# Windowed attention and a real 2D transform on one core: attention stage with one copy of v, row sums out of the values' matmuls, and a new order of the stage's work

## The chip, the cores and the metric

The kernel runs on one core of a Trainium2 chip. A core has five engines with an instruction list each: TensorE (PE in the profile; PEld is its weight loads), VectorE (DVE), ScalarE (ACT), GpSimd (POOL) and SyncE (SP), which here only issues transfers. The lists run independently and wait for one another by semaphores. The metric is the device time of one launch in microseconds, the median of the runs.

## The reference

What is computed, cut to what matters:

```python
# B, H, S, D = 4, 8, 576, 64
scores = (q @ k.T) / 8                                   # per batch and head
attn = softmax over keys with 0 <= row - key < 64        # window 64
x = (attn @ v), heads side by side                       # (4, 576, 512)
X = fft(fft(x, axis=1), axis=2)
u = x + real(X)
un = (u - mean) / sqrt(var + 1e-6)                       # over the 512 channels
x = u + relu(un @ w_ch1) @ w_ch2                         # 512 -> 2048 -> 512
x = x + token mixing of x                                # 576 -> 256 -> 576
out = x + relu(x @ w_ch1') @ w_ch2'                      # 512 -> 1536 -> 512
```

## The kernel before, in words

All sums are fp32. The large products are made of three passes over rounded parts (high x high, low x high, high x low: lines L591 to L593, on TensorE), so each operand is split into a high part (a copy on ScalarE that rounds) and a low part (a subtraction on VectorE).

**The stages.** Attention and transform together run batch by batch and end at about 218 us; then come the first MLP (its first matmul is the product unh, w1h), the token mixing and the second MLP, some 780 us whose lists stay as they are, but for the place of GpSimd's weight splits and the banks of the last transform. In the attention a batch has 5 tiles, t = 0 to 4, which I count through the batches as n = 0 to 19. Tiles 0 and 1 are 128 natural rows, tile 2 is 65 rows in the middle, tiles 3 and 4 are 128 mirrored rows (row S - r beside row r), because the transform folds x by its symmetry: even sum and odd difference of natural and mirrored tiles (GpSimd's `even` L501/L503, VectorE's `odd` L1077/L1079; the 65-row end by `fold_end`, L1089/L1090 on VectorE).

**One tile of attention.** TensorE transposes q and k (`transpose_qk`, L611, 4 matmuls each, into banks 2 and 3 of PSUM); ScalarE copies them to qT or qR and kT (L876 to L885). `scores` (L633) multiplies them, two heads side by side and 64 rows of queries each against 128 keys, into banks 0 and 1. VectorE adds the mask (L1051) and takes the row maximum (L1054); ScalarE takes the exponentials head by head (L891) and reads the row sum from an accumulator after each. TensorE transposes the probabilities (`transpose_probs`, L646, again into banks 2 and 3), ScalarE copies them to pT (L900), and `values` (L659) multiplies by v into bank 4: for each head two matmuls of 128 rows (keys) x 64 columns (queries), the two into the two column halves of the array; in tile 2 one matmul of 128 x 65. VectorE divides by the row sum (`normalise`, L1061, L1063, L1067) and writes the tile of x.

**v.** A group of 64 queries needs 128 consecutive keys, so v lies in the chip's memory nine times per batch, in overlapping windows of 128 rows (`A_KEYS`, `load_v`, L331). Two windows are cut by the edges of the sequence: one has 64 rows, the last has 127.

**The transform.** For batch b - 1, while batch b is in its attention: ScalarE rounds the folded x (`eo_high`, L912 for the end and L914), VectorE takes its low part (L1099), TensorE runs five sequence transforms `seq` (two with the tile t = 2, two with t = 3, the first with t = 1), their results are split (`y_high` L920, `y_low` L1104), and three channel transforms `channels` follow. ScalarE copies the sine part (`z_sine`, L925); VectorE forms cosine part minus and plus sine part (L1116, L1117) and adds the first to the natural tiles of x (L1119, L1120), GpSimd the second to the mirrored ones (`add_mirror`, L511, L512). SyncE stores the natural tiles (`store_u`, L336), GpSimd scatters the mirrored ones (L516).

**What sets the order.** Each engine's list is written out by hand, a loop over the tiles. TensorE, tile n: scores of n + 1, transposed probabilities of n, values of n - 1, q and k transposes of n + 3, with transforms between them. ScalarE: `copy_probs` of n, `probs` of n + 1. SyncE issues in one list q and k (`load_qk`, L322), v, the transform's tables (`seq_raw`, `ch_raw`, L358, L359, behind all v loads of the first batch) and the weights. GpSimd splits the tables as they come, then two weight tiles (`split`, L482, L484), then folds.

## Time and profile before

| | us |
|---|---|
| median of 3 runs | 1010.23 (1003.53 to 1010.29) |
| profiled execution, its own time | 1000.11 |
| its span in the trace | 998.3 |
| granted clock, mean of the span | 0.972 |
| TensorE busy | 928.0 (93%) |
| VectorE busy | 335.3 (34%) |
| ScalarE busy | 241.4 (24%) |
| GpSimd busy | 171.4 (17%) |

The span is what the trace covers of the profiled execution; the rest of its own time lies around it. The shares are means over the whole span, of which the attention and the transform are only the first 218 us; the granted clock is TensorE's, as a share of 2.4 GHz. In rows with a matmul, 64*128 is the array's rows by columns in use, then come the partitions and elements of the result, and an fp32 matmul stands as two records (a tile's 16 values matmuls are x32).

### The profile page before, as it was taken

The numbers are of one execution on the slowest core, as the hardware profiler recorded it, in microseconds if no ns is written. First come the engines' busy times: TensorE is split into PE (matmuls) and PEld (weight loads), VectorE is DVE, ScalarE is ACT, GpSimd is POOL, SyncE is SP. The second block draws the span as 40 slices with busy tenths as digits, with TensorE's granted clock in tenths as the row PEclk, the third lists the DMA queues.
The fourth block names the chain that finished last, engine by engine and source line by source line (L and its number), as shares of the span: only waits on it lengthen the run. The fifth ranks groups of instructions, "written<-read, shape, count | busy, mean of one in ns | idle before, by whom it ended". The sixth has DMA issues, their size and how long they took to land.

```text
span 998.3 us, 14854 instructions
## 1 busy us (share of the span) xinstructions
PE 928.0 (93%) x5744; PEld 828.5 (83%) x5744; DVE 335.3 (34%) x592; ACT 241.4 (24%) x688; POOL 171.4 (17%) x184
## 2 busy tenths in 40 slices
PE   5639798599999999999999999999999999999997
PEld 4528686589999899999999999888999999999996
DVE  2536768772422222222223222453121212121211
ACT  5717675421111111111111111221111111111110
POOL 0081513369620000000000089100000000000000
PEclk9869897899999999999999999999999999999999
DMA  9595652560110010010000344574010101010000
GB/s 204 137 232 109 159 132 58 160 209 25 48 64 1 1 63 0 0 63 0 35 29 1 116 127 148 181 252 147 1 64 1 64 0 57 6 34 29 32 1 32
DMA packets 112832, 75.39 MB, mean 76 GB/s; under 512 B 75336, under 2 KB 90376, under 8 KB 112780
## 3 DMA queue, kind: packets, MB, share of 16 engines
q1 hardware_dynamic: 112140, 72.58, 26.3%
q0 software_dynamic: 640, 2.10, 0.5%
q8 instruction: 36, 0.59, 0.3%
q14 instruction: 16, 0.13, 0.0%
HBM read 55.78 MB, written 18.88 MB: 75 GB/s over the span
## 4 chain that ended last, share of the span: by engine, by line
PE 82%; DVE 5%; SPq 5%; issue 3%; DMA 3%; ACT 1%; DVEq 0%
PE ps L591 26%; PE ps L593 25%; PE ps L592 25%; SPq L331 2%; PE ps L747 2%; PE ps L633 2%; SPq L322 1%; PE ps L611 1%; PE ps L659 1%; DMA yd<-x_out 1%; DMA k_in<-in_k 1%; DMA u_out<-yd 1%; PE ps L646 1%; DVE sc L1051 1%; DMA ubE<-u_out 1%
## 5 line engine op out<-in xcount | busy, mean ns | idle before, releaser
L1240 DVE SCALAR_TENSOR_TENSOR hl<-ps,hh 128x384 fp32r<-128x384 f32 x168 | 93.6, 557 | 451.8 <-ACT hh L981 451.8
L591 PE MATMUL ps<-unh,w1h 128*128 128x384 f32 x672 | 228.8, 341 | 0.1
L593 PE MATMUL ps<-unh,w1l 128*128 128x384 f32 x672 | 226.4, 337 | 0.0
L592 PE MATMUL ps<-unl,w1h 128*128 128x384 f32 x672 | 225.5, 336 | 0.0
L981 ACT ACTIVATE hh<-ps 128x384 fp32r<-128x384 f32 x168 | 82.7, 492 | 539.3 <-PE ps L593 539.3
L593 PE MATMUL ps<-w2h,hl 128*128 128x512 f32 x504 | 199.2, 395 | 0.0
L592 PE MATMUL ps<-w2l,hh 128*128 128x512 f32 x504 | 198.9, 395 | 0.0
L591 PE MATMUL ps<-w2h,hh 128*128 128x512 f32 x504 | 195.9, 389 | 0.0
L591 PEld LDWEIGHTS ps<-unh,w1h 128*128 128x128 f32 x672 | 126.3, 188 | 6.3 <-DVE unl L1175 0.6
L592 PEld LDWEIGHTS ps<-unl,w1h 128*128 128x128 f32 x672 | 126.3, 188 | 5.4
L593 PEld LDWEIGHTS ps<-unh,w1l 128*128 128x128 f32 x672 | 126.0, 188 | 0.0
L593 PEld LDWEIGHTS ps<-w2h,hl 128*128 128x128 f32 x504 | 94.5, 187 | 20.1
L592 PEld LDWEIGHTS ps<-w2l,hh 128*128 128x128 f32 x504 | 94.5, 187 | 16.3
L591 PEld LDWEIGHTS ps<-w2h,hh 128*128 128x128 f32 x504 | 94.7, 188 | 15.4
L482 POOL CAST w1h<-w_raw 128x512 fp32r<-128x512 f32 x28 | 17.3, 619 | 297.9 <-DMA w_raw<-in_moe_w_ch 297.8
L891 ACT ACTIVATE sc<-sc,smax 128x128 f32<-128x128 f32 (+1 forms) x160 | 62.0, 393 | 2.3 <-DVE smax L1054 2.2
L1175 DVE TENSOR_TENSOR unl<-ps,unh 128x512 fp32r<-128x512 f32 x36 | 24.9, 691 | 63.6 <-ACT unh L847 63.6
L611 PE MATMUL ps<-ident,q_in 128*128 128x128 f32 (+1 forms) x80 | 15.3, 325 | 27.7 <-issue 16.2
L847 ACT CAST unh<-ps 128x512 fp32r<-128x512 f32 x36 | 21.1, 586 | 73.9 <-PE ps L747 73.9
L591 PE MATMUL ps<-chh,yh 128*128 128x258 f32 (+5 forms) x60 | 20.2, 337 | 18.1 <-DVE tq L1117 18.1
L1051 DVE TENSOR_TENSOR sc<-ps,mask 128x1024 f32<-128x1024 f32 (+1 forms) x20 | 24.4, 1220 | 36.2 <-PE ps L633 36.1
L484 POOL TENSOR_TENSOR w1l<-w_raw,w1h 128x512 fp32r<-128x512 f32 x28 | 36.1, 1289 | 2.2
(117 smaller groups left out, 952.5 us busy)
## 6 DMA issues: line engine op xcount, KB each, us to landing
v_in<-in_v SPq DMA_DIRECT2D x28, 256.0 KB, 5.0
w_raw<-in_moe_w_ch SPq DMA_DIRECT2D x28, 256.0 KB, 4.2
xt<-x_out SPq DMA_DIRECT2D x20, 256.0 KB, 3.3
ub<-u_mid SPq DMA_DIRECT2D x6, 768.0 KB, 4.5
x_out<-ub SPq DMA_DIRECT2D x6, 768.0 KB, 3.5
q_in<-in_q SPq DMA_DIRECT2D x16, 256.0 KB, 5.0
k_in<-in_k SPq DMA_DIRECT2D x16, 256.0 KB, 5.3
w_raw<-in_moe_w_ch SPq DMA_DIRECT2D x4, 1024.0 KB, 7.1
```

Source lines behind the costliest of these rows:

```text
L331: sp.dma_start(v_in[key][lo - key:hi - key, :].rearrange("p (h d) -> p h d", d=D), v[b, :, lo:hi, :].rearrange("h s d -> s h d")).then_inc ...
L484: pool.tensor_tensor(lo, raw, hi.bitcast(F32), ALU.subtract).then_inc(done, 1)
L591: mm(out_, lhs[0], rhs[0], start=first, stop=False)
L592: mm(out_, lhs[0], rhs[1], start=False, stop=False)
L593: return mm(out_, lhs[1], rhs[0], start=False, stop=last)
L611: last = nc.tensor.transpose(ps[:, 2 + half, P * pair:P * pair + rows], src[0:rows, t, 2 * pair:2 * pair + 2, :].rearrange("s h d -> s (h ...
L847: act.copy(unh[slot][:, :, P * s_:P * s_ + P], ps[:, bank, :].rearrange("p (a b) -> p a b", b=P))\
L891: last = act.activation(sc[0:rows, n % 2, g, :], sc[0:rows, n % 2, g, :], ACT.Exp, bias=smax[0:rows, n % 4, g:g + 1], accum_out=rsum[0:row ...
L981: act.activation(hh_[:, j % 2, :], ps[:, j % 4, 0:BLK], ACT.Relu).then_inc(m["h_hi"], 1)
L1051: tt(sc[0:rows, i, :, :], ps[0:rows, 0:2, :].rearrange("p a (g b) -> p (a g) b", b=P), m_, ALU.add)\
L1175: tt(unl[slot][:, :, P * s_:P * s_ + P], ps[:, bank, :].rearrange("p (a b) -> p a b", b=P), unh[slot][:, :, P * s_:P * s_ + P].bitcast(F32 ...
L1240: nc.vector.scalar_tensor_tensor(hl_[:, j % 2, :], ps[:, j % 4, 0:BLK], 0.0, hh_[:, j % 2, :].bitcast(F32), ALU.max, ALU.subtract)\
```

## The change

**Data.** v is loaded once per batch into one tile of [128, 5, 8, 65], 64 rows further than before so that four loads have 128 rows and the last two 48 and 15; its first row goes to the end of the last slot (`load_v_first`). The 65th column of each head is set to one, so the 65th column of a values matmul is the row sum; the exponentials no longer read the accumulator, and `normalise` adds the epsilon to the sums in PSUM. Keys are counted in chunks of 64 (`A_CHUNK`); where the first chunk is odd, the two halves of the keys stand in reverse order in scores and mask.

**values.** For a head now one matmul of 128 rows x 64 columns (the pair of chunks that lies in one v tile), one of 64 x 64 and, after all heads have had these, a third of 64 x 64 for the other chunk, accumulated; the third ones wait for the first sixteen (`newer_half`). Tile 2 has two of 64 x 65. They go to banks 3 and 4.

**Banks and order.** q and k transposes share bank 2 (each waits for the other's copy) and run 4 tiles ahead; the transposed probabilities go to banks 0 and 1, where the scores are. `values` of n - 1 moves ahead of the transposed probabilities of n. Channel transforms move to t = 4, and t = 0 and 1 of the batch after. ScalarE's copies move accordingly. `fold_end` goes from VectorE to GpSimd and ScalarE's `eo_high` of the end waits for it there. VectorE's `softmax` is cut in two (`masked`, `maximum`) and `add_dft` too: the sums with the sine part (`combine`, the lines of L1116 and L1117) stand between these. GpSimd splits the weights later. SyncE has the new v loads, and stores of the 65-row tile as 64 and 1. The arithmetic of the transform and the MLPs stays.

The diff cut to its core, first the data, SyncE and GpSimd:

```diff
-A_KEYS = ((-WIN, 0), (WIN, 2 * WIN), (193,), (321, 257), (449, 385))
+A_CHUNK = ((-1, 0), (1, 2), (3,), (5, 4), (7, 6))
...
-        v_in = {key: sb(f"v_in{n}", [P, C], F32, at) for n, (key, at) in enumerate(at_kb.items())}
+        v_in = sb("v_in", [P, NT, H, D + 1], F32, 120)
...
-                need(sp, att_ready, n - NT + 1)
-                for key in A_KEYS[t]:
-                    lo, hi = max(key, 0), min(key + P, S)
-                    sp.dma_start(v_in[key][lo - key:hi - key, :].rearrange("p (h d) -> p h d", d=D),
-                                 v[b, :, lo:hi, :].rearrange("h s d -> s h d")).then_inc(v_set[t], 16)
+                need(sp, att_ready, min(n - NT + 2, (b - 1) * NT + NT))
+                lo = P * t + 1
+                for at, rows in ((0, P),) if t < NT - 1 else ((0, 48), (48, 15)):
+                    sp.dma_start(v_in[at:at + rows, t, :, 0:D],
+                                 v[b, :, lo + at:lo + at + rows, :].rearrange("h s d -> s h d")).then_inc(v_set[t], 16)
+
+            def load_v_first(b):
+                need(sp, att_ready, (b - 1) * NT + 1)
+                sp.dma_start(v_in[P - 1:P, NT - 1, :, 0:D], v[b, :, 0:1, :].rearrange("h s d -> s h d")).then_inc(v_first, 16)
...
                 split(ch_raw[:, c, :], chh[:, c, :], chl[:, c, :], tables_ready)
-            split_w1(0, NF1 // 4, NF1 // 4)
-            split_w1(1, NF1 // 4, NF1 // 4)
             pool.wait_ge(mirror_set, 16)
...
-                even(b, 1)
...
+                if t == 4:
+                    fold_end(b)
+                    even(b, 1)
```

TensorE:

```diff
+            def transpose_qk(n, half):
...
+                src, done = ((q_in, q_flipped), (k_in, k_flipped))[half]
+                if half == 0:
+                    pe.wait_ge(qk_in[t], 32 * (b + 1))
+                    need(pe, k_copied, n)
+                else:
+                    need(pe, q_copied, n + 1)
+                stand_alone(pe)
+                for pair in range(H // 2):
+                    last = nc.tensor.transpose(ps[:, 2, P * pair:P * pair + rows],
...
-                pe.wait_ge(k_copied, n + 1)
+                pe.wait_ge(k_copied, n + 2 if t < 2 else n + 1)
+                need(pe, pT_copied, 2 * (n - 1))
...
+                            at = WIN + WIN * i + 1
+                            rhs = kT[part, pair, at:at + P].rearrange("p (a c) -> p a c", a=2)
+                            last = mm(ps[to, r, P * pair:P * pair + P].rearrange("p (a c) -> p a c", a=2), lhs,
+                                      rhs[:, ::-1, :] if i % 2 else rhs, start=True, stop=True)
...
-                for half, copied in enumerate((q_copied, k_copied)):
-                    pe.wait_ge(copied, min(n + 3, TILES))
-                    if n + 3 > TILES:
-                        pe.wait_ge(pT_copied, 2 * n - 1 + half)
-                    stand_alone(pe)
+                pe.wait_ge(scores_masked, min(n + 2, TILES))
...
-                        last = nc.tensor.transpose(ps[:, 2 + half, P * g:P * g + rows],
+                        last = nc.tensor.transpose(ps[:, half, P * g:P * g + rows],
...
+                def part(g, blk, rows, v_tile, start, stop):
+                    head = 2 * (g % 4) + g // 4
+                    to = slice(0, 65) if t == 2 else slice(WIN * blk, WIN * blk + WIN)
+                    return mm(ps[to, 3 + g // 4, (D + 1) * (g % 4):(D + 1) * (g % 4 + 1)],
+                              pT[rows, n % 2, g, to], v_in[rows, v_tile, head, :], start=start, stop=stop,
+                              skip_group_check=blk == 0)
...
-                    head = 2 * (g % 4) + g // 4
-                    for blk, key in enumerate(A_KEYS[t]):
-                        to = slice(0, 65) if t == 2 else slice(WIN * blk, WIN * blk + WIN)
-                        last = mm(ps[to, 4, D * head:D * head + D], pT[:, n % 2, g, to], v_in[key][:, D * head:D * head + D],
-                                  start=True, stop=True)
+                    if t != 2:
+                        part(g, 1, slice(0, P), A_CHUNK[t][1] // 2, True, True)
+                    last = part(g, 0, slice(0, WIN), (A_CHUNK[t][0] + 1) // 2, g % 4 == 0, False)
+                last.then_inc(newer_half, 1)
+                pe.wait_ge(newer_half, n + 1)
+                for g in range(H):
+                    last = part(g, 0, slice(WIN, P), (A_CHUNK[t][0] // 2) % NT, False, True)
...
-                scores(n + 1)
+                if n + 1 < TILES:
+                    scores(n + 1)
+                if n >= 1:
+                    values(n - 1)
...
-                if t == 4 and b >= 1:
-                    channels(b - 1, 0)
                 transpose_probs(n)
-                if n >= 1:
-                    values(n - 1)
+                if n + 4 < TILES:
+                    transpose_qk(n + 4, 0)
                 if t == 0 and b >= 2:
+                    channels(b - 2, 1)
+                if t == 1 and b >= 2:
                     channels(b - 2, 2)
...
-                if t == 4 and b >= 1:
-                    channels(b - 1, 1)
-                if n + 3 < TILES:
-                    transpose_qk(n + 3)
-            transpose_probs(TILES - 1)
-            values(TILES - 2)
+                if t == 4 and b >= 1 and b < LAST:
+                    channels(b - 1, 0)
+                if n + 4 < TILES:
+                    transpose_qk(n + 4, 1)
```

ScalarE and VectorE:

```diff
                     last = act.activation(sc[0:rows, n % 2, g, :], sc[0:rows, n % 2, g, :], ACT.Exp,
-                                          bias=smax[0:rows, n % 4, g:g + 1], accum_out=rsum[0:rows, n % 4, g:g + 1])
+                                          bias=smax[0:rows, n % 4, g:g + 1])
...
+                else:
+                    act.wait_ge(end_folded, b + 1)
...
-                dve.wait_ge(probs_ready, n + 1)
-                nc.vector.tensor_scalar(r, r, SUM_EPS, None, ALU.add).then_inc(row_sum, 1)
+                rows = A_ROWS[t]
+                dve.wait_ge(att_ready, n + 1)
+                o = ps[0:rows, 3:5, 0:4 * (D + 1)].rearrange("p a (g d) -> p a g d", d=D + 1)
+                r = rsum[0:rows, n % 4, :].rearrange("p (a g) -> p a g", a=2)
+                nc.vector.tensor_scalar(r, o[:, :, :, D], SUM_EPS, None, ALU.add).then_inc(row_sum, 1)
...
+                tt(xs[b % 2][0:rows, t, :].rearrange("p (g a d) -> p a g d", a=2, d=D), o[:, :, :, 0:D],
+                   r.unsqueeze(3).broadcast_to([rows, 2, 4, D]), ALU.mult).then_inc(xs_ready, 1)
...
+                masked(n + 1)
+                if t < 3 and b >= 2:
+                    combine(b - 2, t)
+                maximum(n + 1)
...
-                softmax(n + 1)
...
             eo_low(LAST, 1)
+            combine(LAST - 1, 0)
             normalise(TILES - 1)
             odd(LAST, 0)
             add_dft(LAST - 1, 0)
+            combine(LAST - 1, 1)
```

How it moves instructions: TensorE's list in the first batch, around the values of tile 0. ident with sc is the transposed probabilities, kT with qT or qR scores, v_in with pT values, ident with q_in or k_in the transposes of q and k. Before:

```order
L646 MATMUL ps<-ident,sc 128x128 x8
L659 MATMUL ps<-v_in_63,pT 64x64
L659 MATMUL ps<-v_in_64,pT 64x64
L659 MATMUL ps<-v_in_63,pT 64x64
L659 MATMUL ps<-v_in_64,pT 64x64
```

and so on to sixteen. Of the changed kernel, the same place, from the scores of tile 2 on:

```order
L664 MATMUL ps<-kT,qT 65x128 [waits scores_masked,pT_copied,q_copied,k_copied]
L664 MATMUL ps<-kT,qT 65x128 x7
L690 MATMUL ps<-v_in,pT 64x65 [waits v_first,v_set0,pT_copied]
L690 MATMUL ps<-v_in,pT 64x65 x15
L690 MATMUL ps<-v_in,pT 64x65 [waits newer_half]
L690 MATMUL ps<-v_in,pT 64x65 x7
L676 MATMUL ps<-ident,sc 128x128 [waits probs_ready,scores_masked]
L676 MATMUL ps<-ident,sc 128x128 x7
L640 MATMUL ps<-ident,q_in 128x128 [waits qk_in0,k_copied]
L640 MATMUL ps<-ident,q_in 128x128 x3
L640 MATMUL ps<-ident,k_in 128x128 [waits q_copied]
L640 MATMUL ps<-ident,k_in 128x128 x3
```

Sixteen values have become twenty-four with a wait among them, they stand ahead of the transposed probabilities of the next tile, and the transposes of k wait for the copy of q.

GpSimd's list behind the splitting of the tables (chl is the last of them), w1h and w1l being weights, eo the fold. Before:

```order
L484 TENSOR_TENSOR chl<-ch_raw,chh 128x514 [waits pool_step]
L482 CAST w1h<-w_raw 128x512 [waits w1_in0]
L484 TENSOR_TENSOR w1l<-w_raw,w1h 128x512 [waits pool_step]
L482 CAST w1h<-w_raw 128x512
L484 TENSOR_TENSOR w1l<-w_raw,w1h 128x512 [waits pool_step]
L501 TENSOR_TENSOR eo<-xs_76 128x512 [waits xs_ready,mirror_set]
L503 TENSOR_TENSOR eo<-eo 128x255 [waits even_sum]
```

and now:

```order
L500 TENSOR_TENSOR chl<-ch_raw,chh 128x514 [waits pool_step]
L529 TENSOR_TENSOR eo_end<-xs_68 65x255 [waits xs_ready,mirror_set]
L529 TENSOR_TENSOR eo_end<-xs_68 65x255
L530 COPY eo_end<-xs_68 65x2x2
L517 TENSOR_TENSOR eo<-xs_68 128x512 [waits xs_ready]
L519 TENSOR_TENSOR eo<-eo 128x255 [waits even_sum]
```

The two weight tiles are gone from this place, and the fold of the end stands in it.

SyncE's list ahead of the tables. Before:

```order
L322 DMA q_in<-in_q 128x8x64
L322 DMA k_in<-in_k 128x8x64
L331 DMA v_in_71<-in_v 127x8x64
L331 DMA v_in_70<-in_v 128x8x64
L357 DMA mirror<-in_mirror 128x8
L358 DMA seq_raw<-in_dft_seq 128x1932
L359 DMA ch_raw<-in_dft_ch 128x1542
```

and now:

```order
L341 DMA v_in<-in_v 128x8x64
L341 DMA v_in<-in_v 48x8x64
L341 DMA v_in<-in_v 15x8x64
L332 DMA q_in<-in_q 128x8x64 [waits k_flipped,q_flipped]
L332 DMA k_in<-in_k 128x8x64
L371 DMA mirror<-in_mirror 128x8
L372 DMA seq_raw<-in_dft_seq 128x1932
```

The load of 127 rows is gone; pieces of 48 and 15 rows stand there.

## Rows read from the trace of the kernel before

**Rows 1.** Stretches: window, length, PE, PEld, DVE, ACT, POOL, PEclk, DMA, GB/s.
```profile
25.00:50.00 25.00, 16.52 (x264) 14.38 (x263) 13.74 (x23) 19.66 (x80) 1.84 (x2) 0.84 0.53 137
...
75.00:100.00 25.00, 23.36 (x308) 20.38 (x307) 16.42 (x25) 19.77 (x78) 4.57 (x5) 0.98 0.51 109
```

**Rows 2.** The chain of waits, a tile with transforms: start us, us, what.
```profile
88.42 0.88 PE ps L611 x8
89.30 1.03 PE ps L633 x32
...
91.85 0.87 PE ps L646 x8
92.73 0.94 PE ps L659 x16
...
95.88 1.03 PE ps L633 x32
```

**Rows 3.** Timeline around the stall: start, us, instruction [idle before <-releaser].
```profile
25.25 14.72 SPq L331 DMA_DIRECT2D v_in<-in_v  x1
...
48.08 0.72 POOL L482 CAST seqh<-seq_raw 128x644 fp32r<-128x644 f32 x1 [47.63 <-DMA ch_raw<-in_dft_ch]
...
60.65 1.27 POOL L484 TENSOR_TENSOR chl<-ch_raw,chh 128x514 fp32r<-128x514 f32 x1
...
71.74 0.62 ACT L914 CAST eoh<-eo 128x514 fp32r<-128x514 f32 x1 [18.64 <-POOL eo L503]
...
72.95 1.08 PE L611 MATMUL ps<-ident,q_in 128*128 128x128 f32 x4 [15.94 <-issue]
```

**Rows 4.** Timeline of TensorE, scores, last transposes and the MLP's first matmul.
```profile
22.34 1.97 PE L633 MATMUL ps<-kT,qT 64*65 64x128 f32 x16
...
52.41 1.99 PE L633 MATMUL ps<-kT,qT 64*64 64x128 f32 x32
...
106.00 1.10 PE L633 MATMUL ps<-kT,qT 64*64 64x128 f32 x32
...
182.41 1.06 PE L646 MATMUL ps<-ident,sc 128*128 128x128 f32 x8 [1.86 <-ACT sc L891]
...
218.67 0.45 PE L591 MATMUL ps<-unh,w1h 128*128 128x384 f32 x1
```

**Rows 5.** Timeline of TensorE's weight loads, one tile's values and the product behind.
```profile
85.72 1.01 PEld L659 LDWEIGHTS ps<-v_in,pT 128*64 128x64 f32 x32
...
86.80 0.19 PEld L591 LDWEIGHTS ps<-seqh,eoh_end 65*128 65x128 f32 x1
```

**Rows 6.** Timeline of TensorE, channel transform: first matmul to the transposes behind.
```profile
138.87 0.39 PE L591 MATMUL ps<-chh,yh 128*128 128x258 f32 x1
...
140.17 0.28 PE L592 MATMUL ps<-chl,yh 128*128 128x256 f32 x1
140.29 0.28 PE L593 MATMUL ps<-chh,yl 128*128 128x256 f32 x1
140.50 0.38 PE L591 MATMUL ps<-chh,yh 1*128 1x258 f32 x1
...
141.05 1.09 PE L646 MATMUL ps<-ident,sc 128*128 128x128 f32 x8
```

**Rows 7.** Groups of instructions, first 250 us: busy us, mean ns, idle before.
```profile
L891 ACT ACTIVATION_READ_ACCUMULATOR sc<-sc,smax 128x1 f32 x128 | 24.5, 192 | 0.0
...
L1051 DVE TENSOR_TENSOR sc<-ps,mask 128x1024 f32<-128x1024 f32 x16 | 19.5, 1221 | 27.5 <-PE ps L633 27.4
...
L900 ACT COPY pT<-ps 128x512 f32<-128x512 f32 x32 | 17.4, 587 | 8.1 <-PE ps L646 7.9
```

**Rows 8.** Timeline, last tile: normalise's first step, combine, TensorE's channel transform.
```profile
191.47 0.16 DVE L1061 TENSOR_SCALAR rsum<-rsum 128x8 f32<-128x8 f32 x1
...
194.65 0.41 DVE L1116 TENSOR_TENSOR tq<-ps,qs 128x258 f32<-128x258 f32 x1
...
195.54 0.55 PE L591 MATMUL ps<-chh,yh 128*128 128x258 f32 x1 [7.71 <-DVE tq L1117]
```

More of the change, by code:

```diff
@@ L59, in constants, with band, halves @@
     j = np.arange(2 * WIN)[None, :]
-    ahead = p + WIN - j
-    band = (ahead >= 0) & (ahead < WIN)
-    first = band & ((j >= WIN) | (np.arange(P)[:, None] >= WIN))
-    middle = np.arange(P)[:, None] + WIN - 1 - j
-    middle = (middle >= 0) & (middle < WIN)
-    behind = 2 * WIN - 1 - p - j
-    turned = (behind >= 0) & (behind < WIN)
-    end = np.where(np.arange(P)[:, None] == 0, j == 2 * WIN - 1, turned)
-    mask = np.where(np.stack([first, band, middle, turned, end], 1), 0.0, MASKED).astype(np.float32)
+    full = np.arange(P)[:, None]
+    def band(ahead):
+        return (ahead >= 0) & (ahead < WIN)
+    def halves(ok, swap):
+        return np.concatenate([ok[:, WIN:], ok[:, :WIN]], 1) if swap else ok
+    natural, turned = band(p + WIN - 1 - j), band(2 * WIN - 1 - p - j)
+    first = natural & ((j >= WIN - 1) | (full >= WIN))
+    end = np.where(full == 0, j == 2 * WIN - 1, turned)
+    mask = []
+    for ok, chunks in zip((first, natural, band(full + WIN - 1 - j), turned, end), A_CHUNK):
+        blocks = [halves(ok, i % 2) for i in chunks]
+        mask.append(np.where(full < WIN, blocks[0], blocks[-1]) if len(blocks) == 2 else blocks[0])
+    mask = np.where(np.stack(mask, 1), 0.0, MASKED).astype(np.float32)
     s = np.arange(KT * P)[:, None]
@@ L208, in build @@
         pT_copied = sem("pT_copied")
+        newer_half = sem("newer_half")
         att_ready = sem("att_ready")
@@ L275, in build @@
         TILES = B * NT
-        U_BANKS = [5 + u % 3 for u in range((NU + 2 * KT) * LAST)] + [2, 3, 0, 1, 5, 6, 7, 5, 2, 6, 7]
+        U_DMAS = (16, 16, 32, 16, 16)
+        U_BANKS = [5 + u % 3 for u in range((NU + 2 * KT) * LAST)] + [2, 0, 1, 5, 6, 2, 3, 7, 5, 6, 4]
         def released(eng, b, u):
@@ L504, in even, with fold_end @@
                     .then_inc(even_folded, 1)
+            def fold_end(b):
+                rows, half = K_ROWS[2], C // 2 + 1
+                x = xs[b % 2][0:rows, 2, :]
+                pool.wait_ge(xs_ready, b * NT + 3)
+                need(pool, y_ready, NU * b)
+                for a, op in ((0, ALU.add), (1, ALU.subtract)):
+                    pool.tensor_tensor(eo_end[0:rows, a, 1:half - 1], x[:, 1:half - 1], x[:, C - 1:half - 1:-1], op)
+                pool.tensor_copy(eo_end[0:rows, :, 0:half:half - 1],
+                                 x[:, 0:half:half - 1].unsqueeze(1).broadcast_to([rows, 2, 2])).then_inc(end_folded, 1)
             def add_mirror(b, j):
@@ L867, in _, with copy_q @@
             act.wait_ge(cleared, 1)
-            def copy_qk(n):
+            def copy_q(n):
                 t, rows = n % NT, ROWS[n % NT]
-                q_, k_ = [ps[:, 2 + half, :].rearrange("p (a b) -> p a b", b=P) for half in range(2)]
+                q_ = ps[:, 2, :].rearrange("p (a b) -> p a b", b=P)
                 near = 65 if t == 2 else 0
@@ L925, in z_sine @@
                 act.copy(qs[0:K_ROWS[j], 0:LS], ps[0:K_ROWS[j], bank_of(b, NU + 2 * j + 1), 0:LS]).then_inc(z_sin, 1)
-            copy_qk(0)
-            copy_qk(1)
-            copy_qk(2)
+            for n in range(4):
+                copy_q(n)
+                copy_k(n)
             probs(0)
@@ L1117, in add_dft @@
                 tt(d[:, 1, :], zc, qs[0:rows, :], ALU.add).then_inc(z_read, 1)
-                dve.wait_ge(z_read, step + 1)
+            def add_dft(b, j):
+                rows = K_ROWS[j]
+                x, d = xs[b % 2][0:rows, j, :], tq[0:rows, (b * KT + j) % 2, :, :]
+                dve.wait_ge(z_read, b * KT + j + 1)
                 tt(x[:, 0:half], x[:, 0:half], d[:, 0, 0:half], ALU.add)
@@ L1186, in _ @@
                     y_low(b - 1, 4)
-                softmax(n + 1)
+                if t == 1 and b >= 1:
+                    eo_low(b - 1, 0)
+                if t < 3 and b >= 2:
+                    add_dft(b - 2, t)
+                if n >= 1:
+                    normalise(n - 1)
                 if t == 0 and b >= 1:
+                    odd(b - 1, 0)
                     eo_low(b - 1, 2)
-                    odd(b - 1, 1)
-                    if b >= 2:
-                        add_dft(b - 2, 1)
+                    eo_low(b - 1, 1)
                 if t == 2 and b >= 1:
@@ L1234, in _ @@
             for j in range(KT):
+                combine(LAST, j)
                 add_dft(LAST, j)
```

227 lines of the change are left out of this document (106 added, 121 removed).

## The prediction

> **What bounds the kernel now.** I read four views, in this order. First the busy time by stretches of 25 us [rows 1]: between 75 and 100 us TensorE is busy 23.36 of 25 us at a granted clock of 0.98, ScalarE 19.77, VectorE 16.42. Second the chain of waits [rows 2]. From the scores at 89.30 to those at 95.88 are 6.58 us, and the chain never leaves TensorE: q and k transposes 0.88, scores 1.03, transposes of the probabilities 0.87, values 0.94, and what is left, 2.86, is the two sequence transforms, 1.43 each. So in tiles that carry transforms TensorE is the bound, and a microsecond of its work is a microsecond of time. Third the stall [rows 3]: TensorE waits 15.94 us until 72.95. GpSimd gets its tables only at 48.08, splits them until 61.92 and two weight tiles behind them, and only then comes to the even fold; ScalarE's cast has waited 18.64 us for that fold, and the copies of the probabilities stand behind the cast. The tables are late because one v load of 127 rows held SyncE's queue for 14.72 us. Fourth the marks [rows 4]: scores of tile 2 at 22.34, of tile 6 at 52.41, of tile 11 at 106.00, transposes of the last probabilities at 182.41, first matmul of the MLP at 218.67. The lists of the two MLPs and the mixing between are not touched, so what counts is when that matmul starts.
>
> **The change, part by part.**
>
> *Values.* Before, 16 matmuls of a tile take 1.08 us (85.72 to 86.80, 32 records) [rows 5], and the 8 of the middle tile, 65 columns wide, 0.94 (16 records [rows 2]). So a record costs 0.034 us where the two column halves of the array alternate, and 0.06 where all go to one place; a matmul is two records, 0.12 us when it runs alone. After, a tile has 24. The first 16 alternate between 128 rows by 64 columns and 64 rows by 64 columns; the last 8 all use the same 64 rows and 64 columns. What a change of the rows costs stands in a channel transform [rows 6]: its matmuls start 0.12 apart (140.17, 140.29), but the first with one row starts 0.21 after the last with 128: 0.09 more, although nothing is waited for. I take 0.12 + 0.09 = 0.21 for each of the sixteen, since two forms that can't overlap also lose the pairing: 3.3 us. Then the last 8 wait for the first 16 to be finished (newer_half). No row shows TensorE waiting for itself; below it is nothing, above I take a record's modelled 0.28 less its 0.12 spacing, 0.16 [rows 6], and a handoff, 0.25 in all. The last 8 are 16 records of 0.06: 0.96. With one more change of form, 4.6 us instead of 1.08: 3.5 more. In the middle tile all sixteen have 64 rows and 65 columns: 2 x 0.94 + 0.25, some 2.2 instead of 0.94: 1.2 more. Bounds for the usual tile: 2.3 (1.08 + 0.25 + 0.96) if the two forms overlap as before; 3.1 (16 x 0.12 + 0.25 + 0.96) if only the pairing is lost.
>
> The Trainium skill, TensorEngine Tiling (Array Packing), section Key Properties, says that going from one tiling mode to another, and not merely to another tile, drains TensorE. The trace agrees with it at 140.50 [rows 6], by 0.09 us; that page of the skill gives no time.
>
> *Transposes of q and k* share one bank, so k's wait for the copy of q. Where a transform stands between them that is covered. It isn't in the first batch and its successor's first tile: from the end of the probabilities' transposes the two copies of them (0.587 each [rows 7], the first already under way), the copy of q of the same size, k's transposes (half of 0.88) and three handoffs give about 2.0 us until the next scores.
>
> *Scores and transposed probabilities* share banks 0 and 1. The loop is scores 1.03, mask add 1.22, transposes 0.9, copies 1.1 and handoffs [rows 2, 7], under 5 us; TensorE's own list per tile is longer everywhere, so it costs nothing. If the list were short, 5 us would be the floor.
>
> *The exponentials* no longer read an accumulator: 0.192 us eight times a tile [rows 7], 1.5 us of ScalarE. ScalarE isn't the bound, so I count nothing; TensorE's longer list hides it.
>
> *The fold of the 65-row end* goes from VectorE to GpSimd, and ScalarE's cast of it now waits for GpSimd, in the first batch behind the tables. *SyncE* has no 127-row load any more (four of some 14 us each) and half the v traffic. The queue had come to that load at 25.25 [rows 3], and what stands ahead of the tables is shorter now; they should be issued at 25 to 28 and land some 7 us later, so that GpSimd is done with them at about 48 and with the fold at about 51. ScalarE comes to the cast at about 60: no stall. The 15-row piece costs 15/127 of 14.72, 1.7 us, if its rows go at the same pace. If the tables still landed at 48, the stall would be 5 us.
>
> *Start.* Scores of tile 0 now wait for tile 1's k, and q and k of four tiles go through one bank before the first exponential. A step is transposes at the lower of the two clock levels (scores take 1.99 there, at 52.41, instead of 1.10 [rows 4]), so 0.9, a copy and two handoffs, 1.6 us. Two such steps more before the first scores and four behind them put the scores of tile 2 at 30 instead of 22.3 (27.5 if the clock is at 2.4 GHz by then).
>
> *The end.* VectorE's combine of channel part 0 stood behind the last normalise and odd fold (191.47 to 194.65) while TensorE waited 7.71 us for it [rows 8]; now it stands ahead of them: 3.2 us gained.
>
> **The sum,** tile by tile, from 1.03 + values + 0.95 + 0.9 for scores, values, both kinds of transposes. First batch: 7.5 + 2.0 less the 0.95 for q and k that lies inside the wait, 8.5; with a short transpose 8.2, with the middle tile's values 6.1: 8.5 + 8.2 + 6.1 + 8.5 = 31.3 for tiles 2 to 5, so tile 6 at 61.3. Second batch: 8.5; 11 (its transform waits for the last low part); 6.58 - 0.94 + 1.08 + 3.5 = 10.2; 6.58 + 1.2 = 7.8; 7.5 + 2.2 for the channel transform (138.87 to 141.05 [rows 6]) = 9.7: 47.2, tile 11 at 108.5. Third: 9.7, 7.5 + 2.2 + 1.4 = 11.1, 10.2, 7.8, 9.7: 48.5. Fourth, without q and k transposes from its second tile on, and with the values (4.6) that now stand ahead of the last transposes: 9.7 + 10.2 + 9.2 + 6.9 + 4.6 = 40.6, so these start at 197.6, not 182.41. Then 36.3 - 3.2 = 33.1: the MLP starts at 230.7, 12 us later. VectorE has some 30 us of work a batch (16.42 in 25 us [rows 1], less the moved fold) and stays below 47. The profiled execution took 1000.1 us (span 998.3); the sum is 1012. The runs shown stood 3.4 to 10.2 us above that execution (median 1010.2), so I expect 1016 to 1022 and say 1019.
>
> **The rivals.**
> The two forms overlap after all, or drain for nothing: values 2.3 us. That takes 2.3 us off in 16 tiles, some 32 where TensorE is the bound, and leaves the removed stall: -20 us, 980 in the profile's frame, 984 to 990 in the runs'. For it: the column halves did overlap before [rows 5]. Against: 140.50 [rows 6]. It decides as soon as a matmul of the sixteen costs less than 0.16 us, for 12 us over 16 tiles of 16 is 0.05. Chance 0.19.
> Only the pairing is lost, 3.1 us: 1.5 less in 16 tiles, some 21 where TensorE is the bound, so -9: 991, in the runs 995 to 1001. Chance 0.13.
> The clock: between 25 and 50 us 0.84 was granted, with TensorE busy two thirds of the time [rows 1], and scores there went at 1.97 us [rows 4]. A first batch whose values leave the array half empty may run at 1.2 GHz throughout: scores and both kinds of transposes some 0.9 us more each, values 1.6, over 4 us a tile, 20 in all: 1032, in the runs 1035 and more. Against: TensorE's idle stretches become shorter than before. Chance 0.13.
> The removed v traffic and SyncE stall do nothing beyond the one table wait: TensorE waited for a load only around that stall; this is in the sum already.
>
> **How the numbers follow.** Forecast (0.55): +12 us, own range +3 to +20, so 1007 to 1030 in the runs' frame. One per cent, 10 us, is about what a measurement of this kernel can tell from no change. Slower by more: 0.36 of the forecast's 0.55 and the clock's 0.13, 0.49. Within: 0.19, 0.03 of the first rival, 0.09 of the second, 0.31. Faster: 0.16 and 0.04, 0.20. The range from 986 to 1034 leaves out half of the overlap case and most of the clock case.
>
> **What would show it.** Right: a usual tile's values last 4 to 5 us on TensorE with gaps between their weight loads, the middle tile's 2.2; no wait of 16 us in the second batch; tile 2's scores at 30, tile 11's near 108, the last transposes near 198. Wrong: values under 3 us, with tile 11's scores below 100; scores in the second and third batch at 2 us (clock); or TensorE idle in front of scores or transposes by over 1 us a tile, which would mean that the shared banks, not its work, set the pace.

## The result, and the profile after

The changed kernel takes 1068.67 us (median of 4 runs, 1062.66 to 1073.47) where the kernel before takes 1006.88: a ratio of 1.0619, 95% interval 1.0528 to 1.071. It is slower, as forecast, but by 62 us instead of the 12 of the forecast, far outside the range. Its span is 1071.4 us at a mean granted clock of 0.936. The MLP starts at 291.39 instead of 218.67 [rows 4], and span less this mark is 780.0 against 779.6: all of the loss lies in the stage of attention and transform. In what follows a ratio leaves out executions more than 1.5% above the fastest of the same kernel (one of five of a_rows, 1081.75 us, whose trace is the one shown, and two of ten of a_eight); the medians have them.

Stretches of the changed kernel, columns as in [rows 1]:

```profile
25.00:50.00 25.00, 22.00 (x176) 17.37 (x173) 8.39 (x9) 9.59 (x28) 12.15 (x12) 0.70 0.60 134
...
75.00:100.00 25.00, 24.06 (x159) 18.49 (x160) 9.77 (x12) 8.09 (x24) 3.17 (x3) 0.50 0.41 96
...
150.00:175.00 25.00, 24.89 (x190) 20.11 (x190) 10.03 (x18) 7.24 (x19) 11.46 (x13) 0.70 0.21 59
```

TensorE is busy nearly all the time (22.00 to 24.89 of 25 us, before 16.52 and 23.36 [rows 1]), yet the granted clock is 0.50 to 0.70, and it does far fewer matmuls in a stretch (159 against 308 between 75 and 100 us). VectorE is busy about 0.6 and ScalarE 0.4 to 0.5 as long as before: ScalarE has no accumulator to read any more, and both wait for TensorE.

Its timeline, some tiles of TensorE (before: [rows 4]):

```profile
29.04 1.91 PE L664 MATMUL ps<-kT,qT 64*65 64x128 f32 x15
...
76.28 1.98 PE L664 MATMUL ps<-kT,qT 64*64 64x128 f32 x32
78.19 8.63 PE L690 MATMUL ps<-v_in,pT 128*64 128x65 f32 x48
...
107.63 5.39 PE L690 MATMUL ps<-v_in,pT 128*64 128x65 f32 x48
...
118.25 2.37 PE L690 MATMUL ps<-v_in,pT 64*65 64x65 f32 x32
...
126.20 5.72 PE L690 MATMUL ps<-v_in,pT 128*64 128x65 f32 x48
131.85 1.97 PE L676 MATMUL ps<-ident,sc 128*128 128x128 f32 x8
...
137.14 1.11 PE L664 MATMUL ps<-kT,qT 64*64 64x128 f32 x32
138.19 6.82 PE L690 MATMUL ps<-v_in,pT 128*64 128x65 f32 x48
144.94 1.97 PE L676 MATMUL ps<-ident,sc 128*128 128x128 f32 x8
```

Two things stand here. A usual tile's values take 5.39 us where the clock is at the upper of its two levels (2.4 GHz) and 8.63 where it is at the lower (1.2 GHz); the middle tile's take 2.37. And from 126.20 on the clock can be followed through a tile: the values begin at the upper level, the transposes behind them take 1.97 us (the lower level; 1.06 at 182.41 in [rows 4]), transforms follow, the scores at 137.14 take 1.11 again, and behind the next values the transposes are back at 1.97. In both of these tiles the clock falls during the values.

The weight loads of one usual tile (before: [rows 5]):

```profile
107.63 4.05 PEld L690 LDWEIGHTS ps<-v_in,pT 128*64 128x64 f32 x32 [0.17 <-issue]
111.88 1.00 PEld L690 LDWEIGHTS ps<-v_in,pT 64*64 64x64 f32 x16 [0.20 <-PE ps L690]
```

The sixteen that change between 128 and 64 rows take 4.25 us from the first to where the last eight begin, 0.266 a matmul; the last eight, of one form, 1.07, 0.13 a matmul, with a wait of 0.20 for the handoff.

### The profile page after: what moved, and what is told of

It is laid out like the page before. It is cut to its first block, busy times and chain, and to the rows that moved or that the text cites. A ratio compares the mean times of both kernels' runs of the same rounds, so it can differ in the third digit from the quotient of the medians.

```text
span 1071.4 us, 15302 instructions
## 1 busy us (share of the span) xinstructions
PE 1038.4 (97%) x6064; PEld 915.5 (85%) x6064; DVE 328.6 (31%) x580; ACT 227.7 (21%) x528; POOL 176.3 (16%) x196
## 3 DMA queue, kind: packets, MB, share of 16 engines
q1 hardware_dynamic: 95700, 68.39, 22.8%
## 4 chain that ended last, share of the span: by engine, by line
PE 95%; DVE 1%; issue 1%; DMA 1%; ACT 1%; SPq 0%; DVEq 0%; ACTq 0%
PE ps L620 25%; PE ps L622 25%; PE ps L621 25%; PE ps L690 11%; PE ps L676 3%; PE ps L664 3%; PE ps L640 3%; PE ps L792 1%; DMA ubE<-u_out 1%; DMA mask<-in_mask 0%; DVE yd L1332 0%; ACT qR L929 0%; ACT qT L923 0%; SPq L442 0%; DVE unl L1227 0%
## 5 line engine op out<-in xcount | busy, mean ns | idle before, releaser
L690 PE MATMUL ps<-v_in,pT 64*64 64x65 f32 (+2 forms) x896 | 116.5, 272 | 1.2
L690 PEld LDWEIGHTS ps<-v_in,pT 64*64 64x64 f32 (+2 forms) x896 | 90.1, 166 | 28.6 <-issue 4.4
L951 ACT COPY pT<-ps 128x512 f32<-128x512 f32 (+1 forms) x40 | 21.2, 546 | 130.8 <-PE ps L676 130.8
L942 ACT ACTIVATE sc<-sc,smax 128x128 f32<-128x128 f32 (+1 forms) x160 | 48.9, 396 | 0.0
L1227 DVE TENSOR_TENSOR unl<-ps,unh 128x512 fp32r<-128x512 f32 x36 | 24.9, 691 | 66.9 <-ACT unh L894 66.9
```

Of the source, the lines that this page charges most:

```text
L690: return mm(ps[to, 3 + g // 4, (D + 1) * (g % 4):(D + 1) * (g % 4 + 1)], pT[rows, n % 2, g, to], v_in[rows, v_tile, head, :], start=start, ...
L942: last = act.activation(sc[0:rows, n % 2, g, :], sc[0:rows, n % 2, g, :], ACT.Exp, bias=smax[0:rows, n % 4, g:g + 1])
L1227: tt(unl[slot][:, :, P * s_:P * s_ + P], ps[:, bank, :].rearrange("p (a b) -> p a b", b=P), unh[slot][:, :, P * s_:P * s_ + P].bitcast(F32 ...
```

## The experiments

Times are medians; the difference is to the kernel before on the same chip, in the same rounds (1008.18, 1007.61 and 1010.73 us in the three sets).

### Which property of the values costs

**Order of the sixteen alone** (a_grouped):

```diff
-                for g in range(H):
-                    if t != 2:
-                        part(g, 1, slice(0, P), A_CHUNK[t][1] // 2, True, True)
-                    last = part(g, 0, slice(0, WIN), (A_CHUNK[t][0] + 1) // 2, g % 4 == 0, False)
+                if t != 2:
+                    for g in range(H):
+                        part(g, 1, slice(0, P), A_CHUNK[t][1] // 2, True, True)
+                for g in range(H):
+                    last = part(g, 0, slice(0, WIN), (A_CHUNK[t][0] + 1) // 2, g % 4 == 0, False)
```

> The changed kernel with the first sixteen values matmuls of a tile in another order only: first the eight of 128 rows x 64 columns, then the eight of 64 x 64. In the trace of the changed kernel the first 32 records of a usual tile take 4.25 us at 2.4 GHz (0.266 us a matmul), the last 16 take 1.07. Theory 'forms' (what costs is going from one form to the other, sixteen times a tile): 16 records of 0.06, twice 16 of 0.067 and a handoff, about 3.4 us a tile instead of 5.4, 30 us less over 16 tiles, more if the clock recovers: 1010 to 1040 us. Theory 'narrow' (a 64 x 64 matmul or a lone column half is that slow by itself, whatever stands beside it): 5.4 us stay, the time moves by less than 10 us.

Measured: 1000.81 us, 7.4 less than before (ratio 0.9938, 0.9908 to 0.9968), and 68 less than the changed kernel, with the same matmuls, loads and waits. Its values and stretches:

```profile
101.41 3.42 PE L690 MATMUL ps<-v_in,pT 128*64 128x65 f32 x48
```
```profile
25.00:50.00 25.00, 21.04 (x284) 18.13 (x276) 12.85 (x17) 14.71 (x45) 12.20 (x12) 0.93 0.74 160
...
75.00:100.00 25.00, 24.83 (x325) 22.20 (x324) 14.94 (x23) 14.25 (x42) 11.20 (x13) 1.00 0.56 130
...
150.00:175.00 25.00, 24.83 (x307) 22.34 (x305) 20.21 (x34) 12.64 (x39) 7.79 (x8) 1.00 0.25 75
```

The sixteen by their weight loads, against the 4.25 us above:

```profile
101.41 2.08 PEld L690 LDWEIGHTS ps<-v_in,pT 128*64 128x64 f32 x32 [0.17 <-issue]
103.69 1.00 PEld L690 LDWEIGHTS ps<-v_in,pT 64*64 64x64 f32 x16 [0.20 <-PE ps L690]
```

From the first of them to the last eight it is 2.28 us, and 3.42 in all, as the theory 'forms' had it, so a 64 x 64 matmul is not slow in itself. The time is below the expected 1010 to 1040, since the clock came back whole: 0.93 to 1.00.

**Rows or columns** (a_rows): the 64 x 64 ones among the sixteen write to the column half of the others, and the last eight no longer add to them.

```diff
+                def moved(g):
+                    head = 2 * (g % 4) + g // 4
+                    return mm(ps[WIN:P, 3 + g // 4, (D + 1) * (g % 4):(D + 1) * (g % 4 + 1)],
+                              pT[0:WIN, n % 2, g, WIN:P], v_in[0:WIN, (A_CHUNK[t][0] + 1) // 2, head, :],
+                              start=True, stop=True)
...
-                    last = part(g, 0, slice(0, WIN), (A_CHUNK[t][0] + 1) // 2, g % 4 == 0, False)
+                        last = moved(g)
```

> The changed kernel with the 64 x 64 matmuls among the first sixteen moved to the column half of the 128 x 64 ones (the result is wrong there): the rows in use still change between 128 and 64 sixteen times a tile, the column half no longer does. Theory 'the change of rows costs': 5.4 us a usual tile at 2.4 GHz as in the changed kernel, clock low, 1055 to 1075. Rival 'rows and columns must change together': 4.4 us or less, clock above 0.95, below 1025.

Measured: 1069.0 us (ratio 1.0564, 1.0527 to 1.0601): as slow as the changed kernel. Single matmuls stand apart in its timeline, since the two forms have two lines:

```profile
109.17 0.33 PE L690 MATMUL ps<-v_in,pT 128*64 128x65 f32 x2
109.43 0.33 PE L696 MATMUL ps<-v_in,pT 64*64 64x65 f32 x2
109.68 0.33 PE L690 MATMUL ps<-v_in,pT 128*64 128x65 f32 x2
```

Each starts 0.26 us after the one before, with the column half unchanged. It is the change of rows.

**Number of matmuls and the wait** (a_full24): all 24 with 128 rows, `slice(0, WIN)` and `slice(WIN, P)` both made `slice(0, P)`, and all of them take one tile of v.

> The changed kernel with 24 values matmuls a tile as now, the wait among them too, but every one with 128 rows (so the result counts wrong keys): the first sixteen alternate only between the two column halves. Theory 'forms': 1.1 + 0.96 + a handoff, 2.3 us a usual tile instead of 5.4, some 50 us less at 2.4 GHz, and more by the clock: 980 to 1015. Theory 'count and wait' (a third more matmuls and the wait on the first sixteen is the cost): 5.4 stays, time above 1050.

Measured: 983.32 us, 24.9 less than before (0.9774, 0.9734 to 0.9814). The values with their wait take 2.37 us:

```profile
111.21 2.37 PE L690 MATMUL ps<-v_in,pT 128*64 128x65 f32 x48
```

Half as many matmuls again and the wait cost 1.2 us a tile; what makes 5.39 of it is the rows. That comes in two parts: 1.05 from here to the grouped 3.42, where the two column halves no longer alternate, and 1.97 from there.

**Sixteen of 128 rows, all else changed** (a_paired): the third matmul left out, the first two with 128 rows.

> The changed kernel with 16 values matmuls a tile, all of 128 rows x 64 columns (8 of 128 x 65 in the middle tile), as before; what is left out of the result are the older keys, since both groups of queries multiply the same tile of v. All else of the change stays (ones column, banks, order, loads). Theory 'values alone': 1.1 us instead of 5.39 and 0.95 instead of 2.37 make 75 us less at 2.4 GHz, and if the granted clock (0.50 to 0.70 between 25 and 100 us in the changed kernel) is low because of the values it goes back above 0.9 and gives some 35 us more: MLP from about 185 us, time about 960. Theory 'clock by other causes' (the one bank for q and k, the short waits there): the clock between 25 and 100 us stays at 0.5 to 0.7, MLP from about 215, time about 990.

Measured: 975.04 us, 33.1 less than before (0.9675, 0.9628 to 0.9722).

```profile
108.51 1.15 PE L690 MATMUL ps<-v_in,pT 128*64 128x65 f32 x32
```
```profile
75.00:100.00 25.00, 22.42 (x332) 19.53 (x330) 19.95 (x31) 18.70 (x55) 9.92 (x11) 1.00 0.68 165
```

The clock is back (0.93 to 1.00 from 25 to 150 us), so 'clock by other causes' falls; but 75 us from the values and 35 from the clock would have given 960. TensorE isn't the bound any more (busy 19.09 of 25 us between 50 and 75, 21.23 between 125 and 150), so part of what it saves is waited away.

### What lowers the clock

**Same length without changes** (a_padded): the grouped order, each of its eight 128 x 64 matmuls done three times.

```diff
-                        part(g, 1, slice(0, P), A_CHUNK[t][1] // 2, True, True)
+                        for again in range(3):
+                            part(g, 1, slice(0, P), A_CHUNK[t][1] // 2, True, True)
```

> The kernel with the values in groups (three stretches of one form each) and every one of the eight 128 x 64 matmuls done three times, with the same result: sixteen more matmuls, so that a usual tile's values are as long as in the changed kernel (3.42 + 16 x 0.13 = 5.5 us at 2.4 GHz) without its changes of form. Theory 'the alternation itself lowers the clock': the granted clock stays above 0.93 from 25 to 175 us, the MLP starts at 217.7 + 16 x 2.1 = 251, time about 1034. Rival 'any values of that length lower it' (less of the transforms' dense work in each stretch): clock at 0.5 to 0.8 as in the changed kernel, time above 1055.

Measured: 1023.60 us (1.0176, 1.0134 to 1.0218).

```profile
30.59 1.91 PE L664 MATMUL ps<-kT,qT 64*65 64x128 f32 x15
...
38.34 1.09 PE L676 MATMUL ps<-ident,sc 128*128 128x128 f32 x8
...
86.55 5.29 PE L690 MATMUL ps<-v_in,pT 128*64 128x65 f32 x80
```
```profile
25.00:50.00 25.00, 21.26 (x268) 18.65 (x262) 9.45 (x12) 12.04 (x36) 12.18 (x12) 1.00 0.58 126
...
75.00:100.00 25.00, 23.64 (x332) 21.73 (x328) 13.41 (x19) 12.13 (x36) 8.36 (x10) 1.00 0.48 112
...
150.00:175.00 25.00, 24.89 (x325) 22.38 (x324) 15.44 (x26) 12.78 (x37) 6.08 (x7) 1.00 0.27 76
```

Values as long as the changed kernel's (5.29 and 5.39), the same list around them, and 1.00 recorded in all three stretches. In the first of them the record says too much: the scores at 30.59 still take 1.91 us, the time of the lower level; from 38.34 on (1.09) times and record agree. The recorded mean over the span is 0.994 to 0.998 in the four executions of this kernel and 0.936 to 0.957 in the four of the changed one. So it isn't the length of the values, nor the handoffs for q and k, but the sixteen alternating matmuls that bring the clock down. The direct cost came out smaller than expected: 22.8 us over the grouped kernel, not 33; the MLP starts 23.9 us later for 30 us of added matmuls.

**Half as many changes** (a_eight): two of 128 rows, two of 64, and so on.

> The changed kernel with the first sixteen values matmuls in pairs: two of 128 rows, two of 64, and so on, eight changes of form instead of sixteen. By the difference between the changed kernel and the grouped one (4.25 against 2.28 us for the sixteen) a change costs 0.12 us: 4.4 us a tile, 16 us more than grouped if the clock stays up: 1017. If the clock falls with the number of changes, half of the remaining 40 us comes on top: about 1036. If pairs are as bad as single ones, 1068.

Measured: 1018.92 us (1.0079, 1.0041 to 1.0116). Values 4.26 us at 2.4 GHz. Counted from matmul to matmul, the first sixteen have one change of rows in the grouped order, seven here and fifteen in the changed kernel. Six more cost 0.84 us over the grouped 3.42, and fourteen more cost 1.97 (5.39): 0.14 each both times, as much as a matmul.

```profile
85.39 4.26 PE L690 MATMUL ps<-v_in,pT 128*64 128x65 f32 x48
```
```profile
100.00:125.00 25.00, 24.83 (x296) 20.67 (x295) 17.64 (x26) 14.20 (x42) 10.28 (x11) 1.00 0.59 147
125.00:150.00 25.00, 23.79 (x232) 21.44 (x230) 13.52 (x23) 10.39 (x29) 9.85 (x11) 0.80 0.16 45
```

In this trace the recorded clock stays at 1.00 but for single dips (here one stretch with 0.80); at the start it says too much here as well, since the values at 33.27 take 7.10 us. Over the ten executions (1009.57 to 1036.10 us) the mean clock of the span goes from 0.994 down to 0.958, so some may lose more to it than this one. It doesn't fall in proportion: half the alternation costs 18 us over the grouped kernel by the medians and 14 by the ratios, of which its direct time is 13 (0.84 in 16 tiles); the whole costs the clock as well.

### What the rest of the change is worth

**The order without the data** (order_only): windows of v (the 127 rows as 112 and 15), 16 values matmuls into bank 4 and the accumulator as before, in the changed kernel's order of all engines.

> The changed kernel with the data part undone: overlapping windows of v (the 127 rows loaded as 112 and 15), 16 values matmuls of 128 rows into bank 4, row sums by the accumulator of the exponentials; the order of all engines, the shared banks, the fold on GpSimd and the early combine stay. Theory: only the values matter, ScalarE's accumulator reads (1.5 us a tile) and the doubled v traffic hide behind TensorE: as the kernel with 16 values matmuls and the older keys left out, 970 to 980. Rival: the accumulator or the loads stand on the path in the light tiles: 985 or more.

Measured: 977.23 us, 30.4 less than before (0.9701, 0.966 to 0.9742): the order together with the cut load is a gain, and the loss lies in the values. The order alone is less than 30: cutting the load and moving the weight splits are worth some 21 in the kernel before (b_split and b_split_pool, below). The MLP starts at 197.38.

**k's wait for q's copy** (order_only2): in the kernel above q and k transposes go to banks 2 and 3.

> The kernel with the old data and the new order, and q and k transposes again in two banks (2 and 3, which its values leave free), so that k's need not wait for the copy of q. In its trace TensorE waits 0.8 us for that copy in each of tiles 1 to 6 of the first batch and three times at the start. Theory 'these waits are on the path': 4 to 7 us less than 977: 970 to 973. Rival 'the loop through the shared banks 0 and 1 is the bound there' (scores, mask, transposes, copies: some 5 us a tile, which is its pace from 37.5 to 58.9): less than 3 us, mostly from the start.

Measured: 976.00 us, 34.7 less than before (0.9639, 0.9588 to 0.969), the fastest here that computes everything; over order_only it is 1 us by the medians and 4 by the differences, and the intervals overlap, so what the edit itself brings stays open. In both kernels the first batch goes at some 5 to 6 us a tile, near the floor of 5 that the prediction gave for the loop through the shared banks; with two banks the wait stands in front of the probabilities' transposes instead, as the rival had it:

```profile
37.50 0.63 PE L628 MATMUL ps<-ident,k_in 128*128 128x128 f32 x4 [0.83 <-ACT qT L899]
...
42.47 0.63 PE L628 MATMUL ps<-ident,k_in 128*128 128x128 f32 x4 [0.78 <-ACT qT L899]
```
```profile
40.98 1.06 PE L663 MATMUL ps<-ident,sc 128*128 128x128 f32 x8 [1.29 <-ACT sc L918]
46.53 1.06 PE L663 MATMUL ps<-ident,sc 128*128 128x128 f32 x8 [1.36 <-ACT sc L918]
```

The first pair is order_only, the second order_only2.

**The stall alone** (b_split): the kernel before, its 127-row load in two pieces.

```diff
-                    sp.dma_start(v_in[key][lo - key:hi - key, :].rearrange("p (h d) -> p h d", d=D),
-                                 v[b, :, lo:hi, :].rearrange("h s d -> s h d")).then_inc(v_set[t], 16)
+                    for at, to in ((lo, hi),) if hi - lo != P - 1 else ((lo, lo + 112), (lo + 112, hi)):
+                        sp.dma_start(v_in[key][at - key:to - key, :].rearrange("p (h d) -> p h d", d=D),
+                                     v[b, :, at:to, :].rearrange("h s d -> s h d")).then_inc(v_set[t], 16)
```

> The kernel before with one edit: the v load of 127 rows is issued as 112 and 15 rows. Theory 'one late load' (the prediction's step): SyncE's queue comes to the tables some 13 us sooner, GpSimd gets them at about 35 instead of 48, TensorE's wait of 15.9 us in front of the scores of tile 8 shrinks to 3 or less: 10 to 14 us less, 993 to 997. Rival 'GpSimd is late anyway' (two weight tiles stand ahead of the fold): the wait only shrinks to 8 or more and the time by less than 8 us.

Measured: 992.48 us, 15.7 less (0.9856, 0.9816 to 0.9896).

```profile
25.53 2.59 SPq L332 DMA_DIRECT2D v_in<-in_v  x3
```
```profile
37.52 0.72 POOL L483 CAST seqh<-seq_raw 128x644 fp32r<-128x644 f32 x1 [37.07 <-DMA ch_raw<-in_dft_ch]
...
54.83 0.89 POOL L483 CAST w1h<-w_raw 128x512 fp32r<-128x512 f32 x1 [4.38 <-DMA w_raw<-in_moe_w_ch]
```
```profile
62.32 1.08 PE L612 MATMUL ps<-ident,q_in 128*128 128x128 f32 x4 [8.61 <-issue]
```

Three loads in 2.59 us where one held the queue for 14.72 [rows 3], and the tables 10.6 us sooner. TensorE's wait went from 15.94 to 8.61 and not to 3: GpSimd now waits 4.38 us for a weight tile that stands ahead of the fold. The tile behind it starts 10.63 us sooner (62.32 for 72.95). What the medians show beyond that isn't located: the two executions that were traced are only 2 us apart (998.08 and 1000.11). The wait is the rival's, the time somewhat more than the theory's 10 to 14.

**And the weight tiles behind the fold** (b_split_pool): `split_w1(0)` and `split_w1(1)` moved behind the even folds of the first batch.

> The kernel before with the 127-row load issued as 112 and 15 rows and, on GpSimd, the first two weight tiles split behind the even folds of the first batch instead of ahead of them. In the trace with the split load alone TensorE still waits 8.61 us until 62.32, since the weight tiles land at 54.8 and are split until 58.97, ahead of the fold. Theory 'one late fold': that wait goes, 6 to 9 us less than 992: 983 to 986. Rival: something else comes last there (ScalarE's copies, the clock after the first batch), less than 4 us.

Measured: 986.39 us, 21.2 less (0.981, 0.9765 to 0.9854); the MLP starts at 203.29. TensorE's wait of 8.61 us is gone; the same transposes start at 54.66 behind one of 0.49. The step of 6 is at the lower end of what was expected.

**And the early combine** (b_split_pool_tail): `combine(LAST - 1, 0)` ahead of the last normalise.

> The kernel before with the split load, GpSimd's weights behind the fold, and VectorE's combine of channel part 0 of the last but one batch ahead of the last normalise. Theory (the prediction's term for the end): TensorE's wait of 7.71 us for it ends 3.2 us sooner, 983 instead of 986.4. Rival: the channel transform behind it then waits for what follows (the sine copy, the next combine), less than 1 us.

Measured: 989.57 us, 21.2 less than before in its set (0.9786, 0.9749 to 0.9822): no gain that shows. TensorE's wait, 7.71 before [rows 8], is indeed 3.15 shorter:

```profile
181.06 0.55 PE L590 MATMUL ps<-chh,yh 128*128 128x258 f32 x1 [4.56 <-DVE tq L1116]
```

In its one trace the gain doesn't reach the MLP: from the transposes of the last probabilities to its first matmul it is 40.6 us (171.10 to 211.74), where b_split_pool has 36.2 (167.08 to 203.29) with the wait at 7.71. The granted clock differs there, first b_split_pool, then this kernel:

```profile
175.00:200.00 25.00, 16.95 (x110) 15.14 (x111) 17.51 (x32) 5.41 (x12) 14.02 (x14) 0.86 0.39 122
```
```profile
175.00:200.00 25.00, 18.19 (x99) 15.48 (x98) 15.49 (x29) 3.16 (x7) 16.33 (x16) 0.60 0.49 143
```

A gain of 3 us and none can't be told apart by these runs, and whether the early combine has to do with the clock is open.

## Why the prediction was wrong

Put together from differences to the kernel before, the change is: the order and the loads, -30.4 (order_only); 24 matmuls instead of 16, not alternating, with the ones column, +23.0 (grouped, -7.4); the time that the changes take, +23.4 (padded in their place, +16.0); and the clock, +45.8 (the changed kernel, +61.8). Of the +23.0 some 5.5 are the number and the wait (full24, -24.9), the rest the column halves that no longer alternate (3.42 for 2.37 us in 16 tiles). The last two are told apart only as well as the padding, 5.29 us for 5.39, stands in for the changes, and each difference is good to some 4 us, that of the changed kernel to 9.

**The forecast's own mechanism was there.** Changing rows costs, the last eight come as one block after a handoff, and the middle tile takes 2.37 (said: 2.2). The term for a usual tile was too small, 5.39 against 4.6: a change was priced at 0.09 from the one-row matmul in [rows 6], and it is 0.14 (1.97 for fourteen), and a matmul with its change 0.266 instead of 0.21. Over 16 tiles that is 13 us of TensorE. The Trainium skill, TensorEngine Tiling (Array Packing), Key Properties, has the rule that a change of mode drains TensorE while a change of tile alone doesn't. The runs agree in the time, though no row shows a drain itself: 128 rows with two column halves in turn 1.15 us for sixteen matmuls (a_paired), with 64 rows between them 4.25.

**The step that failed is the clock.** The sum took every tile from rows at the upper level. A lower clock was a rival with a chance of 0.13, for the first batch only and at +20 us, and the argument against it was that TensorE's idle stretches become shorter. They did, and the clock fell all the same, in every batch, for 45.8 us: at 0.50 TensorE was busy 24.06 of 25 us. The prediction took 0.84 with TensorE busy two thirds of the time [rows 1] to mean that idle time lowers the clock. But a TensorE that is busy by the profile while its rows alternate through sixteen matmuls is granted the low level too; with the same time spent in stretches of one form it is not. Without that fall of the clock the change would have cost +16.0 us (padded), where the forecast had +12, but that it comes so near is in part luck. By the trace the padded kernel's MLP starts at 241.63, 11 us behind the sum's 230.7, as much as the values were priced short; and from 50 to 200 us it is granted 1.00 in each stretch of 25 us, where the kernel before is granted 0.64 to 1.00, a gain that the sum didn't count.

**The overlap and pairing rivals** did not come about in this kernel. The first was to decide when a matmul of the sixteen costs less than 0.16 us. Grouped, it costs 0.14 (2.28 / 16), but the two forms don't overlap there either: with values of 3.42 us that kernel is the second rival's case (3.1 us, 995 to 1001 said; 1000.81 measured).

**The marks.** Tile 2's scores: 30 said, 29.04 measured. From the transposes of the probabilities through k's, behind q's copy, to the next scores: 2.0 said; 2.04 in the grouped kernel (36.36, where q's transposes start, to 38.40). Tile 6: 61.3 said, 76.28 measured, 59.15 in the grouped kernel. Tile 11: 108.5, 137.14 and 100.37. So the start and the q and k term hold, and the gap grows with the values and the clock. The prediction's own sign for the clock, scores of 2 us in the second batch, came: 1.98 at 76.28.

**Tables and stall.** GpSimd was said to have the tables split at about 48 and no stall to follow; it had them earlier (SyncE issued them at 21.13 and 22.76, not 25 to 28):

```profile
30.73 0.72 POOL L498 CAST seqh<-seq_raw 128x644 fp32r<-128x644 f32 x1 [30.27 <-DMA ch_raw<-in_dft_ch]
...
42.09 1.27 POOL L500 TENSOR_TENSOR chl<-ch_raw,chh 128x514 fp32r<-128x514 f32 x1
...
61.69 1.41 POOL L529 TENSOR_TENSOR eo_end<-xs 65x255 f32<-65x255 f32 x2 [18.33 <-DVE xs L1127]
```

They are done at 43.36 and GpSimd then waits 18.33 us for x; TensorE waits 0.89 us at most in one place from there to 125 us. b_split and b_split_pool show that both parts of this term (the queue, and the weights ahead of the fold) were worth their time: 15.7 and some 6.

**The end.** The combine shortens TensorE's wait by 3.15 where 3.2 was said; whether that reaches the end is not settled. From the last transposes to the MLP 33.1 us were said. The padded kernel, at 0.93 and above there, takes 33.4 (208.19 to 241.63); the changed kernel takes 38.9 (252.49 to 291.39) and the grouped one 38.1 (179.59 to 217.74), both with stretches at the lower level.

**ScalarE's accumulator** was counted at nothing, and order_only, which has it, is as fast as the kernel without it and without the older keys (977.23 and 975.04), to within what these runs can tell: it is hidden.

## What to carry to other kernels

Put matmuls that use the same number of the array's rows next to each other: alternating 128 and 64 rows doubles a small matmul's time, and sixteen alternating matmuls in a tile can bring TensorE's clock to half for the work behind them; a new order of the same instructions gave 68 us back here. A TensorE that the profile shows as busy is not thereby kept at its upper clock, so a change that slows its matmuls down needs a price for the clock in every stage, not only where it idles. And look at what stands in a queue ahead of a table that comes late: cutting one load of 127 rows in two was worth 15.7 us.

## What was not expected of the hardware

Half the alternation (seven changes of rows among sixteen matmuls, 4.26 us a tile) left the clock at 1.00 nearly everywhere in the trace shown. With fifteen (5.39 us) it fell during the block itself in eight of the sixteen usual tiles and was low from their start in four more; in the other four the block ran at the upper level throughout. It could come back during the transforms behind (1.97 at 131.85, 1.11 at 137.14). What it is in the changes that lowers the clock, the change or the thin use of the array between them, no run here tells apart.

The fastest kernel of this study that computes everything is the new order with the old data, its load of 127 rows cut in two, and two banks for q and k: 976.00 us, 3.6% below the kernel before.
